# Turning the attention output in three pieces, in a fused attention and two-layer MoE kernel

### What is the reference?

```python
# 1. delta-rule attention; q, k, v are (4, 8, 768, 48), k_n is k with rows of length 1
for t in range(S):
    y[:, :, t] = einsum('bhd,bhde->bhe', q[:, :, t], state)
    v_old = einsum('bhde,bhd->bhe', state, k_n[:, :, t])
    state += beta[t] * einsum('bhd,bhe->bhde', k_n[:, :, t], v[:, :, t] - v_old)
x = y as (3072 tokens, 384)
# 2. dense gated layer, 384 -> 1536 -> 384
x = (sigmoid(x @ w_gate) * (x @ w_val)) @ w_out
# 3. eight experts, 384 -> 1024 -> 384, best one per token; tokens with x @ w_skip <= 0 pass through
e = argmax(x @ w_router);  p = softmax(x @ w_router)[e]
out = x + p * (relu(x @ w1[e]) @ w2[e])   # active tokens, else out = x
```

### What does the change do?

The turn of chunk q + 1 is cut into three pieces, one for each block of `xT`. For the first chunk they write three different `ps_m` banks one after the other; for the others all write `ps_m[3]`, each placed behind one of the first three parts of the last out tile, and a piece waits until ScalarE has copied the one before. The out projection waits once, at its start, for all 12 products of the chunk, where it waited for 3 and then for more at each part. The gate matmuls wait once for all three copies. Waits of `x_turn` and `rank` are dropped or moved, and GpSimd waits for the last stores of `x2_scratch` ahead of its first index copy and not behind it.

```diff
@@ dense_pieces
-            if t == TT - 1 and part == 1 and q + 1 < Q:
-                pieces.append(("x_turn", q + 1, 0))
+            if t == TT - 1 and part < 3 and q + 1 < Q:
+                pieces.append(("x_turn", q + 1, part))
@@ program_order
-    order += [("x_turn", 0, 0)] + [("pt", 1, i) for i in range(3)]
+    order += [("x_turn", 0, a) for a in range(KT)] + [("pt", 1, i) for i in range(3)]
@@ gather, GpSimd
             nc.gpsimd.tensor_copy(idx_g[:], ids[:, bass.ds(t, 1)]).then_inc(idx_ready, 1)
             copied()
-            if isinstance(t, int) and t == 0:
-                for part in range(TT):
-                    pool.wait_ge(x2_saved[part], 16 * Q)
...
+        for t in range(TT):
+            pool.wait_ge(x2_saved[t], 16 * Q)
         gather(0)
@@ mlp, ScalarE (the waits for xt_done of other stages count KT a chunk, too)
             if stage == "x_turn":
-                act.wait_ge(xt_done, q + 1)
-                for a in range(KT):
-                    nc.scalar.activation(xT[:, a, :], ps_a[:, a, 0:CT], ACT.Copy).then_inc(xt_copied, 1)
+                bank = ps_m[3] if q else ps_m[f]
+                act.wait_ge(xt_done, KT * q + f + 1)
+                nc.scalar.activation(xT[:, f, :], bank[:, 0:CT], ACT.Copy).then_inc(xt_copied, 1)
@@ mlp, TensorE
             elif stage == "x_turn":
-                if q == 0:
-                    pe.wait_ge(ident_ready, 1)
-                    pe.wait_ge(router_copied, 1)
-                pe.wait_ge(y_copied, JS * (q + 1))
-                pe.wait_ge(st_ready, writes(JS * (q + 1) - 1))
+                bank = ps_m[3] if q else ps_m[f]
+                if f == 0:
+                    if q == 0:
+                        pe.wait_ge(ident_ready, 1)
+                    pe.wait_ge(y_copied, JS * (q + 1))
+                    if q == 0:
+                        pe.wait_ge(router_copied, 1)
+                    if q >= 2:
+                        pe.wait_ge(rank_read, q - 1)
+                elif q:
+                    pe.wait_ge(xt_copied, KT * q + f)
                 for j in range(JU):
                     t = slice(j * C, (j + 1) * C)
-                    nc.tensor.transpose(ps_a[:, 0, t], yo[0:C, j, 0:P], ident[0:C, 0:C])
-                    nc.tensor.transpose(ps_a[:, 2, t], yo[C:P, j, CG * W2 - P:CG * W2], ident[C:P, C:P])
-                for j in range(JU):
-                    t = slice(j * C, (j + 1) * C)
-                    nc.tensor.matmul(ps_a[0:C, 1, t], yo[0:C, j, P:CG * W2], ident[0:C, 0:C], start=True, stop=True)
-                    last = nc.tensor.matmul(ps_a[C:P, 1, t], yo[C:P, j, 0:C], ident[C:P, C:P], start=True, stop=True)
+                    if f == 0:
+                        last = nc.tensor.transpose(bank[:, t], yo[0:C, j, 0:P], ident[0:C, 0:C])
+                    elif f == 2:
+                        last = nc.tensor.transpose(bank[:, t], yo[C:P, j, CG * W2 - P:CG * W2], ident[C:P, C:P])
+                    else:
+                        nc.tensor.matmul(bank[0:C, t], yo[0:C, j, P:CG * W2], ident[0:C, 0:C], start=True, stop=True)
+                        last = nc.tensor.matmul(bank[C:P, t], yo[C:P, j, 0:C], ident[C:P, C:P], start=True, stop=True)
                 last.then_inc(xt_done, 1)
             elif stage == "gate":
...
+                    pe.wait_ge(xt_copied, KT * (q + 1))
...
                 for a in range(KT):
-                    if f == 0:
-                        pe.wait_ge(xt_copied, KT * q + a + 1)
...
             elif stage == "val":
...
-                elif f == 0 and q >= 2:
-                    pe.wait_ge(rank_read, q - 1)
...
             elif stage == "out":
                 t, part = f
+                if t == 0 and part == 0:
+                    if q == 0:
+                        pe.wait_ge(wo_in, 16)
+                    pe.wait_ge(prod_ready, NF * (q + 1))
                 step = NF // 4
-                if t == 0:
-                    if part == 0:
-                        if q == 0:
-                            pe.wait_ge(wo_in, 16)
-                        pe.wait_ge(sig_ready, NF * (q + 1) - 1)
-                    pe.wait_ge(prod_ready, NF * q + step * (part + 1))
...
             elif stage == "rank":
                 pe.wait_ge(ind_ready, q + 1)
-                pe.wait_ge(prod_ready, NF * min(q + 2, Q) - 1)
```

More of the change, by code:

```diff
@@ L677, in att @@
                     if s:
-                        dve.wait_ge(xt_done, s // JS)
+                        dve.wait_ge(xt_done, KT * (s // JS))
                     dve.wait_ge(y_done, s + 1)
@@ L847, in att @@
                 if i == 0:
-                    act.wait_ge(xt_done, s // JS)
+                    act.wait_ge(xt_done, KT * (s // JS))
                 elif s < JS:
```

### What did one profiled run look like?

One profiled execution on the slowest core, in us unless ns is written; L12 is line 12 of the kernel. 1 busy time (PEld: TensorE's weight loads), 2 busy tenths in 40 slices (PEclk: granted clock), 3 DMA queues, 4 the chain that ended last, 5 costly groups with the idle time before them and its releaser, 6 DMA issues.

```text
span 966.6 us, 23070 instructions
## 1 busy us (share of the span) xinstructions
PE 938.2 (97%) x10087; PEld 627.2 (65%) x10087; DVE 450.6 (47%) x1100; ACT 163.6 (17%) x346; POOL 104.8 (11%) x136
## 2 busy tenths in 40 slices
PE   4999999999999999999999999999999999999995
PEld 4965656666666566666666665666555688778874
DVE  7967753767567557536753773212012211112121
ACT  3121211120121121122112211211111121111110
POOL 2010100011010110101010001001001222222221
PEclk9999999999999999999999999999999999999998
DMA  8820004003100400050032000000900125551400
GB/s 352 327 107 11 27 19 148 26 3 107 59 27 2 173 19 1 18 173 2 2 110 82 1 2 34 19 1 24 389 30 2 59 59 203 205 187 44 151 26 28
DMA packets 30299, 78.75 MB, mean 81 GB/s; under 512 B 4072, under 2 KB 20120, under 8 KB 29312
## 3 DMA queue, kind: packets, MB, share of 16 engines
q1 hardware_dynamic: 20112, 61.46, 17.5%
q10 hardware_dynamic: 6912, 9.55, 2.7%
q0 software_dynamic: 3184, 6.39, 2.2%
HBM read 65.34 MB, written 13.00 MB: 81 GB/s over the span
## 4 chain that ended last, share of the span: by engine, by line
PE 94%; DMA 2%; DVE 2%; POOL 1%; issue 0%; SPq 0%; ACT 0%; ACTq 0%; DVEq 0%; POOLq 0%
PE ps L1098 20%; PE ps L1074 19%; PE ps L1085 19%; PE ps L1152 9%; PE ps L1164 9%; PE ps L941 3%; PE ps L983 2%; PE ps L1039 2%; DMA prod<-in_turned_moe_w_out 1%; PE ps L998 1%; PE ps L1013 1%; PE ps L955 1%; PE ps L967 1%; PE ps L1028 1%; PE ps L1045 1%; PE ps L1137 1%
## 5 line engine op out<-in xcount | busy, mean ns | idle before, releaser
L1074 PE MATMUL ps<-xT,shared 128*128 128x384 f32 x576 | 204.9, 492 | 0.7 <-ACT xT L860 0.7
L1085 PE MATMUL ps<-xT,shared 128*128 128x384 f32 x576 | 204.7, 492 | 0.0
L1098 PE MATMUL ps<-wo,prod 128*128 128x393 f32 x576 | 201.7, 500 | 0.0
L693 DVE TENSOR_TENSOR prod<-sig,ps 128x384 f32<-128x384 f32 x96 | 52.8, 553 | 226.8 <-PE ps L1085 226.2
L1098 PEld LDWEIGHTS ps<-wo,prod 128*128 128x128 f32 x576 | 106.1, 190 | 72.6 <-issue 0.6
L1074 PEld LDWEIGHTS ps<-xT,shared 128*128 128x128 f32 x576 | 106.7, 190 | 70.2 <-issue 0.8
L1085 PEld LDWEIGHTS ps<-xT,shared 128*128 128x128 f32 x576 | 106.9, 190 | 69.8
L1152 PEld LDWEIGHTS ps<-xgT,arena 128*128 128x128 f32 x816 | 93.7, 192 | 5.1 <-ACT xgT L888 0.8
L1152 PE MATMUL ps<-xgT,arena 128*128 128x128 f32 x816 | 94.0, 275 | 0.6 <-ACT xgT L888 0.6
L865 ACT ACTIVATE sig<-ps 128x384 f32<-128x384 f32 x96 | 47.2, 491 | 272.1 <-PE ps L1074 272.1
L1164 PE MATMUL ps<-arena,hT 128*128 128x384 f32 x272 | 90.5, 486 | 0.0
(11 more groups left out here) (171 smaller groups left out, 706.4 us busy)
## 6 DMA issues: line engine op xcount, KB each, us to landing
arena<-in_moe_w SPq DMA_DIRECT2D x16, 1536.0 KB, 10.9
arena<-in_kq SPq DMA_DIRECT2D x7, 1536.0 KB, 9.0
x_scratch<-x ACTq DMA_DIRECT2D x24, 196.5 KB, 4.0
arena<-in_kn SPq DMA_DIRECT2D x8, 576.0 KB, 4.8
shared<-in_v SPq DMA_DIRECT2D x8, 576.0 KB, 10.2
arena<-in_kr SPq DMA_DIRECT2D x8, 576.0 KB, 4.7
out<-x ACTq DMA_DIRECT2D x24, 192.0 KB, 3.2
prod<-in_turned_moe_w_out SPq DMA_DIRECT2D x1, 2304.0 KB, 13.5
```

Of the source, the lines that this page charges most:

```text
L693: nc.vector.tensor_tensor(prod[:, f, :], sig[:, f % 2, :], ps_m[3 - f % 2][:, 0:CT], ALU.mult)\
L1074: last = nc.tensor.matmul(ps_m[f % 2][:, 0:CT], wg[:, a, f * P:(f + 1) * P], xT[:, a, :], start=(a == 0), stop=(a == KT - 1))
L1085: last = nc.tensor.matmul(ps_m[3 - f % 2][:, 0:CT], wv[:, a, f * P:(f + 1) * P], xT[:, a, :], start=(a == 0), stop=(a == KT - 1))
L1098: last = nc.tensor.matmul(ps_m[t][:, 0:XW], prod[:, a, t * P:(t + 1) * P], wo[:, a, :], start=(a == 0), stop=(a == NF - 1))
```

### How long did it take before?

| | |
|---|---|
| Median of 3 runs | 969.86 us (967.73 to 970.29) |
| Profiled execution | 969.86 us; its span 966.6 us |
| Granted TensorE clock, mean | 0.997 of full speed |
| TensorE matmul (PE) busy | 938.2 us, 97% |
| VectorE (DVE) busy | 450.6 us, 47% |
| ScalarE (ACT) busy | 163.6 us, 17% |
| GpSimd (POOL) busy | 104.8 us, 11% |
| Gate, value and out matmuls (L1074, L1085, L1098) | 204.9, 204.7, 201.7 us busy |
| Chain that ended last | PE 94%, DMA 2%, DVE 2%, POOL 1% |
| Chunks with the first out matmuls directly behind the last value matmuls | 6 of 8, by the chain |
| Largest waits of PE | 6.4 us (DMA of `in_turned_moe_w_out`), 5.9 (DMA of `in_kq`), 1.6 (gather of `xg`), 1.4 in all (ACT `ub`) |

### What was expected?

The prediction took TensorE, busy 97% of the span, to bound the stage. Its terms, 5.7 + 6.3 + 0.4 = 12.4 us on 969.86, gave about 982 us, range 976 to 986.

### Did it help?

The kernel now needs 1.3% more time.

The changed kernel takes 981.13 us (median of 4 runs, 978.68 to 982.84), the kernel before beside it 968.80 us (median of 4, 965.55 to 970.29). The ratio on record is 1.0134, with a 95% interval of 1.0113 to 1.0153; the two medians alone give 1.0127. The profiled spans are 979.7 and 966.6 us, 13.1 us apart.

The account below looks back on a forecast made before the run.

Parts of the forecast that it names:

- TensorE bounds the stage, and every added wait or switch counts in full: Dense chunks: TensorE is busy 97% of the span, so whatever makes it wait or switch goes straight into the time.
- The strongest way to the other side: TensorE's queue hides switches and product wait, first turn gains from overlapping copies: 969.5 us; chance of within 0.3% was 0.05.
- First term: Start of the out projection: waiting for all products costs 0.95 us in six of eight chunks, 5.7 us.
- Second term: Turn in three pieces: 0.4 us for transposes made apart, two more switches of 0.25 us; 0.9 us seven times, 6.3 us.
- The waits for ScalarE's copies hide behind out matmuls: Between turn pieces: waits for the copies should hide behind the 2.0 us of out matmuls there.
- Third term: Tail, at the gather: the index copy, hidden behind the store before, now follows it and costs 0.4 us.
- The removed waits: Scan state and rank stage: these waits ended nothing in the table of waits, so dropping them brings nothing back.

Follow-up runs that it names:

- the old staircase: The changed kernel with the out projection waiting for products part by part again (3, 6, 9, 12) and the rank stage's old wait back: 975.59 us, ratio 1.0078.

### Why was the prediction right, and how its terms came out?

The forecast was 982 us, slower, within 976 to 986, as the sum of three costs; the measured time was 981.13 us against 968.80 for the kernel before (ratio on record 1.0134, interval 1.0113 to 1.0153), and the traces differ by 13.1 us in the span against 12.4 in the sum.

**The main cause.** TensorE has almost no idle time in the dense chunks (it is busy 97% of the whole span, before and after), and the change puts two things in its way in nearly every chunk, of about equal weight. One is a wait for the last gate-value product ahead of the out projection, 6.5 us; the other is that the turn of the attention output is made in three visits in place of one, 6.3 us. With the product waits alone put back as they were, the changed kernel gave back 6.5 us by the stage times of its trace (it took 975.59 us, against 981.13); with the turn whole and the other two parts of the change kept, the kernel took 975.07 us and the 6.3 us were gone. The two parts sum to the whole (6.43 and 6.27 against 12.76 us up to the end of the dense chunks), so neither hides the other.

**TensorE bounds the stage, and every added wait or switch counts in full: right.** Nothing was absorbed by a queue and nothing was given back later. Each chunk's last value matmuls are exactly as late as its first gate matmuls, in all eight chunks within 0.01 us. The strongest way to the other side, 969.5 us, asked for absorption, and for a first turn that gains from copies beside it; no absorption appeared in any of the runs, and the first gate matmul came 0.04 us earlier (67.91 us against 67.95).

**First term, the wait for all products, forecast 5.7 us as six times 0.95: right in mechanism and count, low by 0.8 us.** Six handovers stop, as the chain had told, because in six of eight chunks nothing lies between the last value matmuls and out. Five cost 0.98 or 0.99 us. The two misses: in the fourth chunk VectorE starts the product 0.38 us later after the value matmuls than in the others (0.98 us after the last of them starts, against 0.59), in the trace before as well as after, where the old order had hidden it, so this one costs 1.37; and the second chunk, where a scan step hides most, still costs 0.17. That the last product alone is to blame was shown by letting out start with 11 of the 12 (973.3 us, one run): the whole 6.5 us went, just as with the old staircase.

**Second term, the turn in pieces, forecast 6.3 us as seven times 0.9: right in size, and nearly so in its make-up.** It was put together from 0.4 us for twelve transposes that no longer run in pairs on the two row halves, and 0.25 us for each of two more switches between full and half tiles. The trace prices them from start to start of single records. Going from full-size matmuls into half tiles and back costs 0.33 us, and going straight from one half tiling to the other 0.14. The second visit puts the first price in the place of the second, 0.19 us. The third visit pays 0.33 us and has six transposes of 0.06 us that had run beside their partners, 0.37 us. That makes 0.52 us for switches, where 0.5 was forecast, and 0.37 for the lost pairs, where 0.4 was; together 0.89, as measured. Two visits with the pairs kept (971.27 us, one run) cost 0.19 to 0.20 us a turn more than one, which confirms the first of these. The 0.25 us stood on no row, so that it came this close, as the mean of 0.19 and 0.33, is partly luck.

Order alone is not what matters. With the turn in one piece and six transposes placed behind the other six, a turn cost only 0.18 us more (969.78 us, one run): the second six started while the first six still ran, the first of them ahead of three that stand before it in the program. Only in another visit have they nothing to run beside. A visit of six then holds TensorE for 0.52 us, as a visit of twelve in pairs does, and costs 0.71 in all: six out matmuls alone take 1.98 us (0.33 each), and with the third piece between them out parts start 2.69 us apart (517.99 to 520.68).

The Trainium skill, in "TensorEngine Tiling (Array Packing)", section Key Properties, states that changing the tiling mode, and not just the tile, drains TensorE. The trace agrees as far as it can show this: each change of tiling cost 0.14 to 0.19 us, while paired transposes, on two tiles of one tiling, start 0.003 us apart.

**The waits for ScalarE's copies hide behind out matmuls: right.** Each piece must wait until ScalarE has copied the one before out of the shared bank. With the three pieces written to three banks, and so no wait for a copy (981.12 us, one run), every turn kept its 0.89 to 0.90 us, and the end of the dense chunks moved by 0.02 us.

**Third term, the tail, forecast 0.4 us: right.** GpSimd's index copy stood in the shadow of the last store, and now stands behind it. The first expert matmul is 0.41 us later than the dense chunks account for, and TensorE's wait at the gather is 2.0 us in place of 1.6. No run undid this part alone. In the four other traces with GpSimd waiting ahead of the copy the tail added 0.36 to 0.69 us, and in the two with the old place -0.01 and 0.19, so 0.4 fits, with a scatter of 0.2 to 0.3 us.

**The removed waits (for the scan state, and of the stage that ranks tokens) bring nothing back: right.** No stage of the trace after is earlier than before by more than 0.01 us, counted from the first gate matmul.

### What carries over to other kernels?

When one engine is busy 97% of the span, a merged wait costs whatever its last condition lacks at that moment: look up how long the last producer still runs when the consumer would start, and count the places where nothing stands between the two. Here, asking for 11 of 12 at the start and for the twelfth three parts later cost nothing, and asking for all 12 cost 0.98 us a chunk. Small half-tile work between full-size matmuls is paid by the visit (0.33 us here for going in and out) and by the number of starts (0.06 us for a single transpose or for a pair on the two halves). Six single transposes cost 0.71 us and twelve paired ones the same, so keep such work together, with both halves in one visit.

### What did the runs show of the hardware beyond the forecast?

**Half the clock after the gather wait.** In two of the eight traces the granted clock fell to one half, the lower of its two levels (1.2 GHz), for about 3.4 us in the first expert tile. The windows of the kernel with the turn whole (length, busy us of each engine, then the granted clock as PEclk):

```profile
777.90:781.30 3.40, 3.40 (x19) 3.40 (x18) 0.12 (x1) 1.08 (x4) 0.21 (x1) 0.52 0.23 59
781.30:800.00 18.70, 18.70 (x110) 14.53 (x109) 3.27 (x12) 3.69 (x8) 3.85 (x7) 1.00 0.11 33
```

Its chain over the first 48 expert matmuls:

```profile
776.64 7.25 PE ps L1148 x48
```

The same 48 in the chain of the changed kernel, at full clock:

```profile
785.03 5.62 PE ps L1152 x48
```

So the dip cost 1.6 us. TensorE had been idle for 2.1 us, waiting for the gathered rows, and the clock fell 2.2 us after it began again. In the other run that had the dip it had been idle for 2.3 us (the changed kernel with its pieces in three banks). With 2.0 us idle (the changed kernel, and the same with the product waits put back or relaxed to 11) and with 1.6 to 1.8 us (the kernel before, and the same with the turn unpaired or in two pieces) there was none. In all eight, three matmuls and another wait of 0.6 us follow the idle time. Eight traces don't show that the longer idle time is the cause; this stays open.

**An opening of two lengths.** In the opening stage 28 warming matmuls of 128x256 (they write a spare bank and nothing reads them) took 8.2 us in the trace of before, 8.3 in that of after and 8.0 to 8.1 in two of the experiments, and 6.2 to 6.3 us in the other four; the longest single one took 793 ns in the first four traces and 483 in the others. That shifts the whole trace by about 2 us and has nothing to do with the change: both kernels as profiled have the long opening, and the short one came with four kernels that each hold a part of the change. The granted clock goes with it. In the four long ones the warming matmuls start 0.43 us apart up to 42.2 to 42.6 us and 0.22 us apart from there on, which is where the trace's record of full clock (2.4 GHz) begins. In the four short ones that record begins at 36.4 to 38.1 us, ahead of the first of them, and they start 0.22 us apart from the second on. So in the long openings the clock rose only after some nine of these matmuls had run at half of it (1.2 GHz). Why it rose later stays open. Repeats of the kernel before have both, too, by their spans: 963.8 to 964.3 us in three of eleven, all at a mean granted clock of 0.985, as in two of the short openings, and 965.2 to 968.5 us in the others. This is why all stage times here are counted from the first gate matmul.

**One late start of VectorE, in all eight traces.** In the fourth chunk it starts the last product 0.38 us later than in the others, having been idle for 1.6 us. TensorE's signal that the value matmuls are done comes 0.50 us after the start of the last one, as in every chunk, so the delay is VectorE's. No view names its cause, and it stays open.
